# Attention and two MoE stages on one core: block 1's rows loaded by SyncE, high halves multiplied first, weights requested ahead of q

## What was changed

- `scores` gets a second region (`second_scores`, in the banks of `mixed`), used by tile 1 only. `score(1)` waits no longer for `centre(0)`; `attend(0)` waits for `centre(1)`. The second half of the first `map_v` moves one step later, behind `score(2)`.
- SP's list: weight chunks are requested earlier, ahead of q loads; the ten zero writes are spread over six places instead of one.
- `POOL_V`, `K_AT` and `PLACE_AT[1]` are changed; POOL splits 14 instead of 12 chunks before its first send, and its later sends and splits are regrouped. POOL itself waits for `x_sent_first` and `x_sent_early` and passes them on.
- SP, and no longer ACT, loads block 1's rows (`load_second_rows`).
- Block 0's rows are regrouped, turned and copied in two halves, in two PSUM banks.
- For blocks 0 to 5 `up_high_first`, and for blocks 0 to 4 `down_high_first`, issue the products with the high halves of the rows first and wait for the low halves only then.
- ACT's load of block 3's rows waits for `x_sent_late` itself.

The core of the diff:

```
+        scores, second_scores = (ps[:, bank:bank + 2, 0:HEADS // 2 * KEYS].rearrange("p a (b k) -> p a b k", k=KEYS)
+                                 for bank in (S_BANK, AT_BANK))
+            def load_second_rows():
+                sp.wait_ge(lists_ready, 1)
+                sp.wait_ge(first_known, 2)
+                sp.wait_ge(x_regrouped, 2)
+                row = sp.value_load(block_row[0:1, 1:2], min_val=0, max_val=DUMMY)
+                needed = sp.value_load(first_needs[0:1, 1:2], min_val=1, max_val=2)
+                sp.wait_ge(early_landed, needed)
+                for a in range(QUADS):
+                    sp.dma_start(xs[a * QUAD:(a + 1) * QUAD, :].rearrange("i (t c) -> i t c", t=QUADS),
+                                 x_sorted[bass.ds(row, P), a * P:(a + 1) * P].rearrange("(t i) c -> i t c", t=QUADS)
+                                 ).then_inc(xs_in, 16)
# SP's list from load_w(3) on, after the change (zero(a,b): zero writes a to b-1)
+  w3 w4 q8 k11 v8 w5 w6 q9 v9 v10 w7 zero(0,1) q10 v11 k12 w8 w9 q11 k13 k14 w10 zero(1,2) q12 k15 w11 v12
+  zero(2,3) q13 w12 v13 zero(3,6) q14 v14 w13 zero(6,8) q15 v15 w14 zero(8,9) y_zero w15 q16 q17 w16..w21
+  load_second_rows, wait x_sent_mid, w22, wait x_sent_late, w23..
# the same before
-  w3 q8 k11 v8 w4 q9 v9 v10 w5 q10 v11 k12 w6 q11 k13 k14 w7 q12 zero(0,9) y_zero k15 v12 w8 q13 v13 v14 w9
-  q14 v15 w10 q15 w11 q16 q17 w12..w19, wait x_sent_first, w20 w21, wait x_sent_early, w22,
-  wait x_sent_mid, w23 w24, wait x_sent_late, w25..
# POOL, sends and splits (before: mostly three sends, then a split, in turn from chunk 12 on)
+            send_rows(0, rows[0:4])
+            split_chunk(14)
+            send_rows(0, rows[4:8])
+            split_chunk(15)
+            send_rows(0, rows[8:12])
+            rows = rows_of(1)
+            pool.wait_ge(x_sent_first, 16 * FIRST_SENT)
+            pool.sem_inc(first_landed, 1)
+            split_next(1, 0, second_chunk(0), 2 * STAGE)
+            send_rows(1, rows[0:5])
+            split_next(1, 1, second_chunk(1), 2 * STAGE)
+            send_rows(1, rows[5:10])
+            pool.wait_ge(x_sent_early, 16 * EARLY_SENT)
+            pool.sem_inc(early_landed, 1)
+            send_rows(2, rows_of(2))
+            split_next(1, 2, second_chunk(2), 2 * STAGE)
+            send_rows(3, rows_of(3))
# PE
-                if t >= 1:
-                    pe.wait_ge(centred, t)
+                if t >= 2:
+                    pe.wait_ge(centred, 1 if t == 2 else t)
+            def up_high_first(b, expert):
...
+                for n in range(F // BANK):
...
+                    for k in range(KD):
+                        if b == 0 and n == 0 and k == KD // 2:
+                            pe.wait_ge(xs_hi_made, 1)
+                        pe.matmul(to, xs_hi[:, k, :], w_split[:, hi[k]], start=k == 0, stop=False)
+                        pe.matmul(to, xs_hi[:, k, :], w_split[:, lo[k]], start=False, stop=False)
+                    if n == 0:
+                        pe.wait_ge(xs_split, b + 1)
+                    for k in range(KD):
+                        mm = pe.matmul(to, xs_lo[:, k, :], w_split[:, hi[k]], start=False, stop=k == KD - 1)
+                    mm.then_inc(h_summed, 1)
# down_high_first does the same with hT_hi and hT_lo, in two halves of four k each
# ACT, blocks 0 and 1
-            act.activation(h_sb[:, 0:D].rearrange("p (k a j) -> p a k j", k=KD, a=QUADS),
-                           xs[:, :].rearrange("p (a k j) -> p a k j", k=KD, a=QUADS), ACT.Copy).then_inc(x_regrouped, 1)
-            copy_rows(0)
+            for half in range(2):
+                act.activation(h_sb[:, half * D // 2:(half + 1) * D // 2].rearrange("p (k a j) -> p a k j", k=2, a=QUADS),
+                               xs[:, :].rearrange("p (a k j) -> p a k j", k=KD, a=QUADS)[:, :, 2 * half:2 * half + 2, :],
+                               ACT.Copy).then_inc(x_regrouped, 1)
+            for half, (turned, made) in enumerate(((half_turned, half_hi_made), (xs_turned, xs_hi_made))):
+                act.wait_ge(turned, 1)
+                act.activation(xs_hi[:, 2 * half:2 * half + 2, :].rearrange("p a b -> p (a b)"),
+                               ps[:, ROWS0_BANKS[half], 0:D // 2], ACT.Copy).then_inc(made, 1)
...
-            act.wait_ge(first_known, 2)
-            load_by_quads(row_early(1, early_landed))
# tables
-SPLIT_FIRST = 12
+SPLIT_FIRST = 14
-POOL_V = {0: (4, 5), 1: (6, 7), 3: (8,), 4: (9, 10), 5: (11,), 8: (12,), 9: (13,), 10: (14,), 11: (15,)}
+POOL_V = {0: (4, 5), 1: (6, 7), 5: (8,), 6: (9, 10), 7: (11,), 12: (12,), 13: (13, 14, 15)}
-K_AT = {1: (4,), 2: (5, 6), 3: (7,), 5: (8,), 6: (9, 10), 7: (11,), 10: (12, 13), 11: (14, 15)}
+K_AT = {1: (4,), 2: (5, 6), 3: (7,), 4: (8,), 5: (9,), 6: (10, 11), 8: (12, 13), 11: (14,), 12: (15,)}
-PLACE_AT = tuple(t + 6 for t in TURN_END[:-2])
+PLACE_AT = (TURN_END[0] + 6, TURN_END[1] + 7)
```

More of the change, by code:

```diff
@@ L336, in stored, with scores_of @@
             return sum(1 for g in range(groups) if m < OUTS[g])
+        def scores_of(t):
+            return second_scores if t == 1 else scores
         def second_chunk(n):
@@ L364, in load_w, with zero_rows_of @@
                              ).then_inc(w_in[n % RING], 16)
+            def load_second_rows():
[9 more added lines that the diff above has]
+                                 ).then_inc(xs_in, 16)
+            def zero_rows_of(first, end):
+                for row in ZEROED[first:end]:
+                    sp.dma_start(x_sorted[row:row + P, :], zero_rows[:, :]).then_inc(x_zeroed, 16)
             load_k(0)
@@ L405, in _ @@
             load_v(10)
-            load_w(5)
+            load_w(7)
+            sp.wait_ge(zeros_made, 1)
+            zero_rows_of(0, 1)
             load_q(10)
@@ L596, in await_last_use @@
                 pool.wait_ge(blocks_done, end)
-            for c in range(6, CHUNKS):
-                if c == 9:
+            for c in range(3, CHUNKS):
+                if c == 6:
                     pool.wait_ge(x_sent_mid, 16 * MID_SENT)
-                if c == 13:
                     pool.wait_ge(x_sent_late, 16 * LATE_SENT)
+                    pool.sem_inc(first_landed, 1)
+                    pool.sem_inc(early_landed, 1)
                 split_next(1, c, second_chunk(c), 2 * STAGE)
@@ L733, in _ @@
                     pe.wait_ge(ident_made, 2)
+                if step == VMAP_AT[0] + 1:
+                    map_v(0, 1)
                 if 0 <= step - 1 < TILES:
@@ L737, in _ @@
                     attend(step - 2)
-                if step in VMAP_AT:
+                if step in VMAP_AT[1:]:
                     map_v(VMAP_AT.index(step), 1)
@@ L752, in halves3 @@
                 return pe.matmul(out_ap, lhs_lo, rhs_hi, start=False, stop=last)
-            def up(b, expert, turned=True):
+            def up_high_first(b, expert):
+                base = expert % 2 * (2 * STAGE)
+                pe.wait_ge(split, expert * CHUNKS + CHUNKS)
+                if b == 0:
+                    pe.wait_ge(half_hi_made, 1)
+                else:
+                    pe.wait_ge(xs_hi_made, b + 1)
+                for n in range(F // BANK):
+                    to = ps[:, H_BANK + n, :]
+                    hi, lo = ([bass.ds(base + (part * STAGE + k * F + n * BANK), BANK) for k in range(KD)]
+                              for part in range(2))
+                    for k in range(KD):
[8 more added lines that the diff above has]
+                    mm.then_inc(h_summed, 1)
@@ new lines, in down_high_first @@
+            def down_high_first(b, expert):
+                base = expert % 2 * (2 * STAGE)
+                if b > 0:
+                    pe.wait_ge(y_copied, b)
+                to = ps[:, Y_BANK, :]
+                for half in range(2):
+                    ks = range(half * KF // 2, (half + 1) * KF // 2)
+                    hi, lo = ({k: bass.ds(base + (part * STAGE + W2 + k * D), D) for k in ks} for part in range(2))
+                    pe.wait_ge(hT_hi_made, b * 2 + half + 1)
+                    for k in ks:
+                        pe.matmul(to, hT_hi[:, k, :], w_split[:, hi[k]], start=k == 0, stop=False)
+                        pe.matmul(to, hT_hi[:, k, :], w_split[:, lo[k]], start=False, stop=False)
+                    pe.wait_ge(hT_split, b * 2 + half + 1)
+                    for k in ks:
+                        mm = pe.matmul(to, hT_lo[:, k, :], w_split[:, hi[k]], start=False, stop=k == KF - 1)
+                    if half == 0:
+                        mm.then_inc(half_down, 1)
+                mm.then_inc(blocks_done, 1)
@@ L756, in up @@
+            def up(b, expert):
                 base = expert % 2 * (2 * STAGE)
@@ L768, in turn_first_rows @@
             def turn_first_rows():
-                pe.wait_ge(x_regrouped, 1)
-                for k in range(KD):
-                    mm = pe.transpose(ps[:, XT_BANK, k * P:(k + 1) * P], h_sb[:, k * P:(k + 1) * P], ident[:, :])
```

(15 more changed lines are left out.)

125 lines of the change are left out of this document (58 added, 67 removed).

## The computation

```
# 1. attention over keys and values that are averaged by 8 along the sequence
k_p = k.reshape(4, 8, 72, 8, 64).mean(axis=3);  v_p likewise
scores = (q @ k_p^T) / 8;  attn = softmax(scores);  x = attn @ v_p      # x: 2304 tokens x 512
# 2. mixture of 8 experts, two per token
logits = x @ w_gate;  noisy = logits + log1p(exp(x @ w_noise)) * noise
pick the two largest per token, weights = softmax over the two
out[token] = sum of weight * (relu(x @ w1[e]) @ w2[e])                  # 512 -> 1024 -> 512
# 3. a dense pair
h = out @ w_in;  y = max(0.01 * h, h) @ w_out                           # 512 -> 2048 -> 512
```

## The kernel as it stood

| what | value |
|---|---|
| median of 3 runs | 1002.19 us (1001.68 to 1005.34) |
| the profiled execution's own time | 1003.08 us |
| its span, first to last instruction | 1001.4 us |
| PE busy in the span | 973.0 us (97%) |
| DVE, POOL, ACT busy | 700.3, 398.8, 252.3 us |
| mean granted clock of PE | 0.989 |

### Its profile

One profiled execution on the slowest core, in us unless ns is written; L12 is line 12 of the kernel. 1 busy time (PEld: TensorE's weight loads), 2 busy tenths in 40 slices (PEclk: granted clock), 3 DMA queues, 4 the chain that ended last, 5 costly groups with the idle time before them and its releaser, 6 DMA issues.

```text
span 1001.4 us, 16570 instructions
## 1 busy us (share of the span) xinstructions
PE 973.0 (97%) x4703; PEld 818.0 (82%) x4704; DVE 700.3 (70%) x1445; ACT 252.3 (25%) x466; POOL 398.8 (40%) x455
## 2 busy tenths in 40 slices
PE   5999889999999999999999999999999999999998
PEld 4989667888888888888888888888888888888886
DVE  5787625899999999999999945456636646662222
ACT  3543112211211121121121113222222222222222
POOL 5758883563819092836547069301000101000000
PEclk9998899999999999999999999999999999999999
DMA  8875554352626263534536145211010101001001
GB/s 306 277 245 209 200 190 116 97 176 73 178 67 182 65 172 101 138 120 116 150 94 175 45 116 148 64 43 43 22 63 22 43 1 63 22 1 43 0 1 43
DMA packets 72362, 105.84 MB, mean 106 GB/s; under 512 B 9472, under 2 KB 31616, under 8 KB 72320
## 3 DMA queue, kind: packets, MB, share of 16 engines
q1 hardware_dynamic: 35456, 63.59, 21.2%
q10 hardware_dynamic: 31104, 22.82, 7.1%
q0 software_dynamic: 5760, 18.88, 5.7%
HBM read 77.21 MB, written 28.05 MB: 105 GB/s over the span
## 4 chain that ended last, share of the span: by engine, by line
PE 87%; POOL 7%; DMA 2%; issue 2%; SPq 1%; DVE 1%; ACT 0%; POOLq 0%; DVEq 0%
PE ps L750 27%; PE ps L752 27%; PE ps L751 27%; POOL x_sorted L526 3%; PE ps L672 1%; POOL w_split L561 1%; PE ps L699 1%; POOL w_split L503 1%; DMA w_raw<-in_wall_dram 1%; SPq L418 1%; POOL w_split L559 1%; PE ps L682 1%; DMA k_raw<-in_kT_dram 1%; DMA x_sorted<-x_rows,slots_i 1%; POOL w_split L501 0%
## 5 line engine op out<-in xcount | busy, mean ns | idle before, releaser
L1412 DVE STREAM_TRANSPOSE ps<-ps 32x256 f32<-32x256 f32 x592 | 275.8, 466 | 13.4
L561 POOL TENSOR_TENSOR w_split<-w_raw,w_split 128x512 fp32r<-128x512 f32 x144 | 187.4, 1302 | 12.0
L559 POOL TENSOR_SCALAR w_split<-w_raw 128x512 fp32r<-128x512 f32 x144 | 91.3, 634 | 166.9 <-PE ps L752 165.3
L1621 DVE TENSOR_TENSOR g_sb<-h_small,ps 128x512 f32<-128x512 f32 (+1 forms) x80 | 50.8, 634 | 134.5 <-ACT h_small L1185 134.2
L750 PE MATMUL ps<-w_split,xs_hi 128*128 (+1 forms) x344 | 135.0, 393 | 6.4 <-DVE xs_lo L1400 5.3
L750 PE MATMUL ps<-w_split,hT_hi 128*128 (+1 forms) x344 | 134.3, 390 | 1.2 <-DVE hT_lo L1430 1.2
L751 PE MATMUL ps<-w_split,xs_hi 128*128 (+1 forms) x344 | 134.6, 391 | 0.0
L752 PE MATMUL ps<-w_split,xs_lo 128*128 (+1 forms) x344 | 134.5, 391 | 0.0
L751 PE MATMUL ps<-w_split,hT_hi 128*128 (+1 forms) x344 | 133.9, 389 | 0.0
L752 PE MATMUL ps<-w_split,hT_lo 128*128 (+1 forms) x344 | 133.8, 389 | 0.0
L619 POOL DMA_INDIRECT y_in<-y_blocks,y_rows x36 | 34.6, 961 | 238.4 <-DVE x L1564 194.0
(11 more groups left out here) (197 smaller groups left out, 1425.8 us busy)
## 6 DMA issues: line engine op xcount, KB each, us to landing
w_raw<-in_wall_dram SPq DMA_DIRECT2D x160, 256.0 KB, 2.8
xs<-x_sorted ACTq DMA_DIRECT2D x172, 64.0 KB, 2.4
y_blocks<-y_sb ACTq DMA_DIRECT2D x43, 256.0 KB, 2.1
k_raw<-in_kT_dram SPq DMA_DIRECT2D x16, 288.0 KB, 4.8
q_sb<-in_qT_dram SPq DMA_DIRECT2D x18, 256.0 KB, 4.9
v_raw<-in_vT_dram SPq DMA_DIRECT2D x16, 288.0 KB, 5.4
out_dram<-h_sb SPq DMA_DIRECT2D x10, 256.0 KB, 2.0
x_sorted<-zero_rows SPq DMA_DIRECT2D x9, 256.0 KB, 3.6
```

Source lines behind the costliest of these rows:

```text
L559: pool.tensor_scalar(hi, w_raw[:, a, :], 1.0, 0.0, ALU.mult, ALU.add).then_inc(split_hi, 1)
L561: pool.tensor_tensor(lo, w_raw[:, a, :], hi.bitcast(F32), ALU.subtract).then_inc(split, 1)
L1412: ins = dve.transpose(ps[a * QUAD:(a + 1) * QUAD, HT_BANK:HT_BANK + 2, :] .rearrange("p n (k t i) -> p (n k) t i", t=QUADS, i=QUAD)[:, :, ...
L1621: dve.tensor_tensor(g_sb[:, f % 2, 0:n], h_small[:, f % 2, 0:n], ps[:, H2_BANK + f % 2, 0:n], ALU.max).then_inc(g_made, 1)
```

## Forecast, written ahead of the run

PE is busy almost throughout from 151.47 us, so only the start of that tail can move. Terms of 11.7 us off the profiled 1003.08 gave 991.4, less 0.9 for the median 990.5 us; range 985.5 to 996.5.

## On the chip

Change in run time: -1.2%.

The changed kernel took **991.62 us** (median of 4 runs, 988.83 to 992.8) against 1002.42 us for the kernel before (4 runs of the same comparison): a ratio of 0.988, with a 95% interval of 0.9863 to 0.9897. The forecast was 990.5 us in a range of 985.5 to 996.5, and faster: right. The profiled execution took 992.23 us with a span of 990.7, where the kernel before had 1003.08 and 1001.4. So the spans differ by 10.7 us, the medians by 10.8.

The account below looks back on a forecast made before the run.

Parts of the forecast that it names:

- G: Before up(2): block 2's rows come within 1 us of on time through earlier sends; 2.1 of the 2.84 us gap.
- H: Behind the gap before up(2): the half-clocked stretch goes with that gap; 1.7 us.
- I: Before block 3: the gap of 1.05 us shrinks because the last send comes earlier; 0.8 us.
- D's subtraction: Before block 0: the subtraction for the low halves leaves the path; 0.85 us.
- E: At down(0): with high halves first, the subtraction of one half is no longer waited for; 0.7 us.
- F: Before up(1): SP issues block 1's rows earlier and a subtraction of 0.69 us leaves their path; 0.7 us.
- A: Start of the attention: tile 1's scores in banks of their own remove two waits of PE; 2.0 us.
- B: DVE-bound attention steps: moving K sums to other steps takes one sum out of that stretch; 0.7 us.
- C: Attention behind the 1.12 us gap: the clock no longer falls once that gap shrinks; 1.6 us.
- D's halves: Before block 0: regrouping and copying its rows by halves save some 0.2 to 0.3 us each.
- The first, last attention tiles at full clock: End of the attention: turning and attending run at full clock, 3.9 us more gained, 986.6 us; chance 15%.
- The attention gains only A: Attention: the clock falls elsewhere and the K moves bring nothing; 992.8 us plus small stalls, up to 995; chance 15%.

Follow-up runs that it names:

- experiment 9: The changed kernel timed and profiled again with no edit; 991.69 us.
- experiment 5: The kernel before with only the new order of SP's loads and of POOL's sums, splits and sends; 997.47 us, ratio 0.9941.
- experiment 1: The changed kernel with SP's list and POOL's order of sums, splits and sends put back as before; 1000.05 us, ratio 0.9974.
- experiment 2: The changed kernel with high and low products issued together again in up and down of the first blocks; 994.36 us, ratio 0.9915.
- experiment 11: The changed kernel with place(1) in step 16 and SP reading the number of needed sends before waiting for the lists; 989.58 us, ratio 0.9873.
- experiment 3: The changed kernel with tile 1's scores in the same PSUM space as all others and the first map_v's second half at its old step; 993.06 us.
- experiment 4: The changed kernel with the K sums at their old steps; 991.56 us, ratio 0.9892.
- experiment 10: The changed kernel with block 1's rows loaded by ACT, block 0 whole, K sums and place(1) at their old steps; 992.3 us, ratio 0.9904.
- experiment 12: The kernel of experiment 11 with K sums 14 and 15 both in step 11; 988.67 us, ratio 0.9858.
- experiments 6 and 7: The changed kernel with block 1's rows loaded by ACT again, 991.69 us; and with block 0 regrouped, turned and copied whole, 991.71 us.
- Experiment 8: The changed kernel with place(1) back in step 16; 990.65 us, ratio 0.9875.

## Looking back

### Why the prediction was right, step by step

**The frame** held. PE's tail is untouched but for 0.75 us, and its start decides: predicted near 140, found at 140.02 (139.03 in experiment 9).

**G, H, I, the order (predicted 2.1 + 1.7 + 0.8 = 4.6).** Right, and the largest part: 5.9 us alone in experiment 5, and 2.88 + 2.92 = 5.8 in the two stretches of the table that end at `up(2)` and `up(3)`. The working came out at the right end partly by errors that cancel. The first send came at 67.89, not at 65: only 19.2 - 12.5 = 6.7 us of waiting for weights went, not 12, and 2.7 us of waiting for V loads went too, a term that the working didn't have. Of these 2.9 us the two landings gave 1.5 back, since they cost 2.00 and 2.50 us of idle time instead of 3 each, and the third turn was sent at 117.90 (its last send began at 116.94), where 117 was written. The last of all was at 126.48 (127). What the prediction left out is the interplay: undone, the order costs 8.4 us, 2.5 more than it brings alone, since a faster front meets a landing that is still late, with ScalarE's queue held by the wait (experiment 1).

**D's subtraction, E, and the subtraction in F (0.85 + 0.7 + 0.69 = 2.2).** Right: high halves first is worth 2.7 in experiment 2 (2.2 to 3.5 by the ratios). E with F, 1.4 in the prediction, is 1.22 in the profile's stretch from `up(0)` to `up(1)`.

**A (2.0).** In the profile 1.31; undone 1.4. The mechanism is right: `score(1)` and `score(2)` now stand where PE was idle, and what is left is the wait for DVE's V sums (1.13 us; 1.71 and 0.75 in experiment 11). What took 0.9 off it is the clock at the start: in the profile of after the first transposes still ran at half clock (1.92 us for eight, 1.04 later). In experiment 11 they did not, and `score(0)` to `score(3)` took 20.90 - 9.02 = 11.88 us, 2.2 less than before. The old form took 14.07 us with the transposes at 1.77 us (the kernel before) and at 1.04 (experiment 3): there DVE was the bound.

**B and C (0.7 + 1.6).** Wrong in size: undone, they cost nothing that shows in the time (991.56). B was sized at a whole sum of K; from `score(0)` to the turning of tile 17 the changed kernel took 80.70 and 80.71 us in its two profiles and experiment 4 took 80.83, so B is worth 0.13 where the clock holds. The step that failed is C: "the only gap of that stretch which was followed by a fall was that of 1.12". The gap of 1.11 in experiment 4 and one of 1.28 in experiment 10 had no fall behind them; one of 1.32 in experiment 5 and one of 0.71 in experiment 12 did. So the length of the gap does not decide whether the clock falls, and the 1.6 us should have been a chance, not a term. What decides it, no run here shows. The Trainium skill, TensorE: Matmul & The Clock Gate, "What's actually happening", says that the window in which activity is judged runs free of the kernel; that would make it a matter of when the gap comes, and these four cases agree with it. The profile of after still shows 1.62 gained there against the profile of before, and that is the clock, not B: before, `score(13)` took 2.62 us instead of 1.71 and the turning behind it 1.80 instead of 1.07. Two rows of the timeline of before:

```profile
68.06 2.62 PE L672 MATMUL ps<-k_pool,q_sb 128*64 128x144 f32 x16
70.61 1.80 PE L682 MATMUL ps<-ident,probs 128*72 128x128 f32 x8
```

**D's halves and F (0.5 and 0.7).** The trace shows 0.4 (gap 0.78 against 0.35) and 0.5 (lists to issue 2.3 against 1.8), and the times show nothing of either alone (experiments 6 and 7); with the K steps they show about 2 us (experiments 8 and 10). F took SP's reading for 1.0 us; it took 1.8, because it reads two numbers one after the other behind the lists. Experiment 11 reads one of them ahead and gets 1.05.

**Costed at nothing: `place(1)` one step later.** That cover failed. It was to end together with the half-clocked transposes. Where these did run at half clock (experiments 3 and 9) there is no gap; with these at full clock the gap of 0.82 before `attend(16)` appeared. Experiment 8 takes it away.

**The rivals.** The first, last attention tiles at full clock, did come true in the profiled execution (3.77 us for 32 matmuls), but not in that of experiment 9 (7.01). Its chance of 15% was low: 7 of the 13 profiles of kernels with any part of the change show 3.70 or 3.77 us there. It gave 2.38 us in that stretch with D's share in it, not 3.9 beside D, since `rank(2)` then waited 1.55 us for DVE and the clock fell during that wait. GpSimd late by 5 us, a late K and a tail that nothing reaches: none occurred. "The attention gains only A" is close to the truth of the median, as B and C brought next to nothing alone; high halves first and the order brought more than written.

That the sum of 11.7 us came so near to 10.8 is in part luck. In the profile the stretches that the terms name gained 1.31 + 1.62 + 2.38 + 1.22 + 2.88 + 2.92 = 12.33 us, of which the 1.62 and a part of the 2.38 are the clock of this one execution, and the start and the tail, which the sum left out, took 1.62 back.

### What to carry to other kernels

When an engine is held in order behind a wait for another engine's transfers, first move those transfers; only then do gains ahead of them reach the end, and the move is worth more together with them than alone. Don't book a clock fall behind one gap as a term of the sum when a single profile shows it: give it a chance, and profile the same kernel twice before explaining a difference of 1 to 3 us. Gaps of about half a microsecond that a trace shows closed (block 0's halves, rows by SP) were here not to be found in the time one by one; put back together they were. And a part that loses can hide parts that win, as `place(1)` did in experiment 10.
